# Outer products of keys and values as three column tiles of 32, placed behind the second half of the transposes

**Profile.** How to read it: one execution, slowest core, us unless ns; L and a number is a source line. 1 busy time by engine, 2 the same in 40 slices (tenths; PEclk the granted TensorE clock), 3 DMA queues, 4 the chain that set the end, 5 groups by cost and what they waited for, 6 DMA issues and landing times.

```text
span 1088.1 us, 21444 instructions
## 1 busy us (share of the span) xinstructions
PE 967.8 (89%) x6847; PEld 893.7 (82%) x6848; DVE 576.8 (53%) x969; ACT 556.9 (51%) x1029; POOL 357.1 (33%) x344
## 2 busy tenths in 40 slices
PE   0559889889779999999999999994599999999996
PEld 0247777778679999999999999983489988999985
DVE  4589999988665554545454555447122222222221
ACT  5567778766466666666666666651122222222221
POOL 0134434345116453635353535330111222211211
PEclk9889999999899999999999999995699999999998
DMA  9326655336247664646565555656787857771110
GB/s 179 53 45 105 110 97 103 53 67 176 46 140 247 209 231 151 217 162 207 169 200 185 184 193 176 199 173 197 236 254 248 271 180 252 251 249 39 38 37 2
DMA packets 209977, 172.18 MB, mean 158 GB/s; under 512 B 152583, under 2 KB 157762, under 8 KB 209536
## 3 DMA queue, kind: packets, MB, share of 16 engines
q1 hardware_dynamic: 202832, 160.01, 51.4%
q0 software_dynamic: 3968, 10.82, 3.1%
q10 hardware_dynamic: 3120, 0.59, 0.4%
HBM read 111.58 MB, written 61.18 MB: 159 GB/s over the span
## 4 chain that ended last, share of the span: by engine, by line
PE 75%; DVE 9%; issue 5%; DMA 5%; ACT 4%; DVEq 0%; SPq 0%; ACTq 0%; POOL 0%; POOLq 0%
PE bank L1562 19%; PE bank L1573 18%; PE bank L1670 12%; PE bank L1700 12%; DMA wexp<-expert_parts 3%; PE bank L1678 2%; PE bank L1528 2%; PE bank L1592 1%; PE bank L1481 1%; PE bank L1465 1%; PE bank L1488 1%; PE bank L1646 1%; DVE kT L1190 1%; DVE kf L1184 1%; DVE ranges L1129 1%
## 5 line engine op out<-in xcount | busy, mean ns | idle before, releaser
L1390 DVE SCALAR_TENSOR_TENSOR rr<-bank,rr 128x384 f32<-128x384 f32 x128 | 71.3, 557 | 141.0 <-ACT rr L916 141.0
L1562 PE MATMUL bank<-x_hi,win_lo 128*128 (+1 forms) x384 | 133.9, 349 | 5.3 <-DVE range L1376 5.3
L662 POOL CAST ew_hi<-ew_raw 128x512 fp32r<-128x512 f32 x96 | 62.1, 647 | 228.0 <-DMA ew_raw<-in_moe_w 227.9
L664 POOL TENSOR_TENSOR ew_lo<-ew_raw,ew_hi 128x512 fp32r<-128x512 f32 x96 | 129.6, 1350 | 15.4 <-issue 7.6
L1573 PE MATMUL bank<-wout_hi,g_lo 128*128 128x384 f32 x384 | 129.0, 336 | 2.0 <-DVE g_lo L1395 2.0
L1562 PE MATMUL bank<-x_hi,win_hi 128*128 (+1 forms) x384 | 130.2, 339 | 0.0
L1562 PE MATMUL bank<-x_lo,win_hi 128*128 (+1 forms) x384 | 129.9, 338 | 0.0
L1573 PE MATMUL bank<-wout_hi,g_hi 128*128 128x384 f32 x384 | 128.8, 335 | 0.0
L1573 PE MATMUL bank<-wout_lo,g_hi 128*128 128x384 f32 x384 | 128.4, 334 | 0.0
L981 ACT CAST hT_hi<-bank 128x512 fp32r<-128x512 f32 x62 | 33.4, 590 | 185.2 <-PE bank L1678 185.2
L1700 PE MATMUL bank<-wexp,hT_hi 128*128 x496 | 126.9, 337 | 0.0
(11 more groups left out here) (196 smaller groups left out, 2090.5 us busy)
## 6 DMA issues: line engine op xcount, KB each, us to landing
wexp<-expert_parts SPq DMA_DIRECT2D x96, 512.0 KB, 4.7
ew_raw<-in_moe_w SPq DMA_DIRECT2D x96, 256.0 KB, 3.0
expert_parts<-ew_hi SPq DMA_DIRECT2D x96, 256.0 KB, 2.0
expert_parts<-ew_lo SPq DMA_DIRECT2D x96, 256.0 KB, 2.4
ar<-in_a_re SPq DMA_DIRECT2D x24, 192.0 KB, 4.6
qs<-in_q SPq DMA_DIRECT2D x24, 192.0 KB, 2.9
ks<-in_k SPq DMA_DIRECT2D x24, 192.0 KB, 3.5
vs<-in_v SPq DMA_DIRECT2D x24, 192.0 KB, 2.9
```

What stands on the lines that cost most here:

```text
L662: nc.gpsimd.tensor_copy(ew_hi[:, i % PB, :], ew_raw[:, i % PB, :]).then_inc(piece_hi, 1)
L664: nc.gpsimd.tensor_tensor(ew_lo[:, i % PB, :], ew_raw[:, i % PB, :], ew_hi.bitcast(F32)[:, i % PB, :], ALU.subtract).then_inc(piece_split, 1)
L1390: nc.vector.scalar_tensor_tensor(out=r, in0=bank[f % HB][:, 0:GT], scalar=TURN, in1=r, op0=ALU.mult, op1=ALU.mult).then_inc(g_full, 1)
L1562: last = mm(bank[f % HB][:, 0:GT], w[:, kk, f * P:(f + 1) * P], x[:, bass.ds(g * G, G), kk, :], start=(m == 0), stop=(m == len(parts) - 1))
```

**Old kernel.**

| | before |
|---|---|
| median of 3 runs | 1089.18 us (1087.47 to 1089.72) |
| the profiled execution | 1089.95 us, its span 1088.1 us |
| PE busy | 967.8 us (89%) |
| PEld busy | 893.7 us (82%) |
| DVE busy | 576.8 us (53%) |
| ACT busy | 556.9 us (51%) |
| POOL busy | 357.1 us (33%) |

**Computes.**

```python
batch, n_heads, seq, head_dim = (4, 8, 768, 48)
for t in range(S):
    ar, ai = (a_re_n[:, :, t, :, None], a_im_n[:, :, t, :, None])
    new_re = ar * S_re - ai * S_im
    new_im = ar * S_im + ai * S_re
    kv = np.einsum('bhd,bhe->bhde', k[:, :, t], v[:, :, t])
    S_re, S_im = (new_re + kv, new_im)
    y[:, :, t] = np.einsum('bhd,bhde->bhe', q[:, :, t], S_re)
```

**Patch.** Each head's outer product, one matmul with 96 weight columns, becomes three matmuls with 32 weight columns each, into three column tiles; the moving operand (128x48) is read for each of the three. The call of `outer` goes from between the two halves of `turn` to behind the second, directly ahead of `output`.

```diff
@@ outer(n) @@
             for h in range(H):
-                last = mm(bank[5][0:2 * D, h * D:(h + 1) * D],
-                          kf[:, n % 2, h, :, :].rearrange("p s d -> p (s d)"),
-                          vs[:, n % RING, h, 0:D], start=True, stop=True)
+                for third in range(2 * D // QUARTER):
+                    rows = slice(third * QUARTER, (third + 1) * QUARTER)
+                    last = mm(bank[5][rows, h * D:(h + 1) * D],
+                              kf[:, n % 2, h, :, :].rearrange("p s d -> p (s d)")[:, rows],
+                              vs[:, n % RING, h, 0:D], start=True, stop=True,
+                              tile_position=(0, third * QUARTER))
             last.then_inc(u_done, 1)
@@ the order of the work on TensorE @@
         for n in range(NT):
             turn(n, 0)
+            turn(n, 1)
             if n % C < C - 1:
                 outer(n)
-            turn(n, 1)
             if n > 0:
                 output(n - 1)
```

**Outcome.** Change in run time: +0.95%.

| | before | after |
|---|---|---|
| median of 6 runs each | 1089.02 us (1087.47 to 1090.53) | 1099.28 us (1095.58 to 1102.30) |
| ratio to before | | 1.0095 (95% interval 1.0072 to 1.0118) |
| the profiled execution | 1089.95 us, span 1088.1 us | 1099.56 us, span 1097.7 us |

The change costs 10.3 us. In the new file lines from 1500 on are shifted by three: the outer products are L1500 (before L1498), scores L1511 (L1508), output L1531 (L1528), and the feed-forward layer's first matmul L1565 (L1562).

A forecast was written before the change was run, and what follows sets the result against it. VectorE was taken to pace attention tiles with its extra work, TensorE the others. Outer products 0.95 - 0.52 = 0.43 us later per tile, 8.6 us over 20 tiles, about 40% kept: 3.4 us; forecast 1092.5 us, between 1086.5 and 1099.

The forecast's parts named there:

- The outer products in three column tiles take an estimated 0.95 us: Attention, TensorE: length of a tile's outer products after the change, taken between 0.53 us (by moving columns) and 1.42 us (output's rate).
- Behind the second half of the transposes the outer products cost their whole length, where in the old place they cost 0.52 us: Attention, decay sum to output: the old place fills TensorE's wait for VectorE's copy, costing 0.52 of 1.32 us; moved, all counts.
- the 0.43 us forecast: Attention, each tile with outer products: output and phase sum come 0.95 - 0.52 = 0.43 us later.
- Of 8.6 us over 20 tiles "I take about 40%: 3.4 us": Attention, 20 tiles with outer products: 8.6 us later in sum, about 40% kept, since much vanishes where VectorE sets the pace.
- They become 48 instructions instead of 16: Outer products on TensorE: 48 instructions, priced by time there, 1.42 us at the output's rate or 0.53 us by moving columns.

**Why the prediction was right in direction and wrong in size.**

- **The main cause.** The change costs 10.3 us (1089.02 to 1099.28 us), and most of it, some 8 us, is TensorE running out of instructions once. TensorE's instructions come in blocks of 16 KB; in the trace such a block is 256 records, and the place where one ends is called a boundary here. At one boundary, in the middle of a tile's output, TensorE stands still for 3.01 us, and the scores and the decay sum behind it run at a granted clock of 0.50 (3.71 and 1.28 us instead of 1.98 and 0.65 us). The block that it lacked started 7.5 us after the boundary ahead of that one was passed, in a stretch in which three 1 MB loads of weights filled the DMA engines. Shifting TensorE's instructions by 80, with 20 small matmuls at the program's start, brought the changed kernel to 1092.28 us, 1.0023 times before; shifting by 256, which leaves the boundaries where they were, to 1102.34 us, 1.0116 times. Issuing the weights one tile later shrank this stop to 0.82 us and made one of 3.02 us at the next boundary, 256 records on; the kernel took 1100.98 us. So the weights account for some 2.2 of the 3.01 us; the rest of the delay was there with idle DMA engines too, and its cause stays open.
- **The outer products in three column tiles take an estimated 0.95 us: nearly.** They took 0.81 us (1.32 us before).
- **Behind the second half of the transposes the outer products cost their whole length, where in the old place they cost 0.52 us: nearly.** With the place changed alone, and matmuls of 1.32 us, the way from a tile's decay sum to its output grew from 3.72 to 4.33 us and the kernel to 1101.73 us. With the three column tiles it grew only to 3.82 us, and without outer products it is 3.20 us: they cost 0.62 us, 0.19 us less than their length. So the loss in a tile was 0.62 - 0.52 = 0.10 us instead of the 0.43 us forecast.
- **Of 8.6 us over 20 tiles "I take about 40%: 3.4 us": near by luck.** The changed kernel without the late refill (shifted by 80) is 2.2 us slower than before. But at 0.10 us a tile the 20 tiles add up to 2.0 us and not 8.6 us, and the 2.2 us came about otherwise than thought: where VectorE paces the work the loss vanished altogether (six tiles took 61.81 us before and 61.78 us after); what stayed arose at the end of VectorE's extra work, part of it from a lower clock after the emptied gap (0.50 for 3 us, behind 2.10 us of waiting, at one such place).
- **The step that failed.** "They become 48 instructions instead of 16" was priced as time on TensorE alone. The sum has no term for bringing the instructions, and that term was most of the loss. 64 more records per tile, weight loads counted, make TensorE use up 256 records in 6.9 us in the tiles near 265 us (260.83 to 267.70 us); before, 256 took 8.1 us there. The next block was ready only 9.9 us after the boundary: 7.5 us to the start of its packet, 0.9 us for the packet, 1.5 us from landing to the first instruction. In the kernel before the packet started 3.4 us after the boundary that was passed there among the same loads.
- **How much hangs on the number of instructions, and how much on where the boundary falls, was not separated.** The three column tiles at the old place have as many instructions and were not slower (1088.80 us, 0.9993 times before): there a boundary was passed 5 us behind the issue of the loads, and the packet started 2.7 us later. The kernel before had an estimated 2.3 us to spare (8.1 us for 256 records, less 3.4 us to the packet, 0.9 us for it and 1.4 us from its landing). Neither was tried with its boundaries shifted.
- **The last 1.4 us** of the longer span arise behind the feed-forward layer, between 725 and 855 us: the lag is 8.1 us at the layer's end and 9.6 us from 855 us on. They were not traced to a cause.

The Trainium skill, page "Runtime: NRT & Kernel Launch", section "Instruction fetch mechanics", says that the instruction memory is a FIFO, refilled in blocks of 16 KiB, 256 instructions, by a DMA queue of the sequencer's own. The trace agrees: packets of 16,384 bytes, and eight stops in four traces all at the same remainder of 256. The Trainium skill calls the cost of a boundary mostly hidden; here, at one boundary of each of three kernels, beside 3 MB of loads, it was 3.0 to 3.9 us of standstill.

**What to carry to other kernels.**

When a change multiplies small instructions on an engine, price their supply too: count the records per block of 256, see how long the engine takes for them, and look at when the next block's packet starts and what else is on the DMA queues then. A stop in a row of matmuls that wait for nothing, which the profile can only call "issue", is read together with the packets of the instruction queue; a few idle instructions at the start of the program shift all boundaries and show at little cost whether it is that. Work that fills a wait is nearly free where it stands: moved out of the gap it has to shrink to what it really cost there, here 0.52 us of 1.32 us.

**What was not expected of the hardware.**

The supply of instructions can come late beside large loads. Among three 1 MB loads the packet of a block of instructions started 7.5 us after the boundary ahead of it in the changed kernel and 7.9 us with the loads a tile later; where the boundary was passed 3.6 us ahead of the loads, it started 1.2 us after it. Not all of this is the loads: with the loads a tile later the packet at the old place still started 5.4 us after the boundary, over DMA engines that were idle from 261 to 264 us. After landing it took some 1.4 to 1.5 us more until TensorE went on (269.2 to 270.71 us; 276.4 to 277.85 us). The stop costs more than its length, because after 3 us of standstill the granted clock is 0.50 for the scores that follow.
